# Attention of blocks 1 and 2 done window by window between the products of the block ahead, and weight sums formed in place in two buffers

**Trace summary.** The page is one execution under the profiler, slowest core; times in us unless marked ns, Lnnn a source line. Parts: engine busy times, 40 slices in busy tenths (PEclk is TensorE's granted clock), DMA queues, the critical chain, the costliest instruction groups (busy, mean ns, idle before and its releaser), DMA issues.

```text
span 1106.5 us, 18181 instructions
## 1 busy us (share of the span) xinstructions
PE 1034.0 (93%) x5760; PEld 842.7 (76%) x5760; DVE 811.0 (73%) x1177; ACT 733.2 (66%) x1414; POOL 500.9 (45%) x542
## 2 busy tenths in 40 slices
PE   6767779998999999999999999999999999999998
PEld 5666667876677888878788888876688888888886
DVE  5678426767966768947669768879778889488783
ACT  4787546647646658756569567766477797577763
POOL 2564358950178950478810665300856303555100
PEclk9998789998999999999999999999999999999999
DMA  9889436677557587656697343376543675433672
GB/s 326 273 268 324 146 109 200 207 227 257 180 179 222 186 292 241 184 181 214 206 302 215 117 155 96 89 245 186 165 141 95 207 239 169 153 97 118 186 219 86
DMA packets 180206, 213.06 MB, mean 193 GB/s; under 512 B 18064, under 2 KB 157328, under 8 KB 180112
## 3 DMA queue, kind: packets, MB, share of 16 engines
q1 hardware_dynamic: 180112, 211.89, 60.9%
HBM read 165.68 MB, written 46.14 MB: 191 GB/s over the span
## 4 chain that ended last, share of the span: by engine, by line
PE 68%; POOL 12%; DVE 7%; issue 5%; DMA 4%; ACT 3%; SPq 0%; ACTq 0%; POOLq 0%; DVEq 0%
PE ps L558 22%; PE ps L559 21%; PE ps L560 21%; POOL wr L751 7%; POOL prob L730 2%; DVE hl L1103 2%; DMA wraw<-in_w 2%; PE ps L528 2%; ACT prob L791 2%; PE ps L540 1%; DVE wr L1023 1%; PE ps L553 1%; DVE s L1092 1%; DMA quarter<-in_w 1%; POOL wsum L742 1%
## 5 line engine op out<-in xcount | busy, mean ns | idle before, releaser
L751 POOL TENSOR_TENSOR wr<-wraw,wr 128x256 fp32r<-128x256 f32 x384 | 355.5, 956 | 442.6 <-ACT wr L829 441.9
L558 PE MATMUL ps<-xs,wr 128*128 128x512 f32 x672 | 265.0, 394 | 13.1 <-POOL wr L751 5.5
L558 PE MATMUL ps<-hl,wr 128*128 128x512 f32 x672 | 265.8, 396 | 12.1 <-DVE hl L1103 10.5
L1103 DVE TENSOR_TENSOR hl<-s,hl 128x512 fp32r<-128x512 f32 x336 | 229.9, 700 | 63.0 <-ACT hl L901 62.1
L559 PE MATMUL ps<-xs,wr 128*128 128x512 f32 x672 | 263.1, 391 | 0.0
L560 PE MATMUL ps<-xs,wr 128*128 128x512 f32 x672 | 263.1, 391 | 0.0
L560 PE MATMUL ps<-hl,wr 128*128 128x512 f32 x672 | 262.6, 391 | 0.0
L559 PE MATMUL ps<-hl,wr 128*128 128x512 f32 x672 | 262.6, 391 | 0.0
L829 ACT CAST wr<-wraw 128x512 fp32r<-128x512 f32 (+1 forms) x356 | 206.0, 594 | 74.5 <-DMA wraw<-w_scr 48.0
L901 ACT CAST hl<-s 128x512 fp32r<-128x512 f32 x336 | 201.4, 619 | 53.3 <-PE ps L560 51.7
L558 PEld LDWEIGHTS ps<-hl,wr 128*128 128x128 f32 x672 | 126.7, 189 | 52.6 <-issue 27.0
(11 more groups left out here) (53 smaller groups left out, 1099.0 us busy)
## 6 DMA issues: line engine op xcount, KB each, us to landing
wraw<-w_scr SPq DMA_DIRECT2D x384, 128.0 KB, 2.9
wraw<-in_w SPq DMA_DIRECT2D x288, 128.0 KB, 2.4
wr<-l_scr SPq DMA_DIRECT2D x192, 128.0 KB, 3.2
quarter<-in_w SPq DMA_DIRECT2D x32, 512.0 KB, 4.8
w_scr<-wsum SPq DMA_DIRECT2D x32, 512.0 KB, 3.5
qk_sb<-in_qk SPq DMA_DIRECT2D x24, 640.0 KB, 7.5
l_scr<-wr SPq DMA_DIRECT2D x96, 128.0 KB, 2.3
v_sb<-in_v SPq DMA_DIRECT2D x24, 384.0 KB, 5.6
```

Of the source, the lines that this page charges most:

```text
L558: pe.matmul(ps, w_hi, x_hi_, start=first, stop=False, skip_group_check=True)
L751: pool.tensor_tensor(wr[:, n % WR, LO, :], wraw[:, n % WR, LO, :], wr[:, n % WR, HI, :].bitcast(F32), ALU.subtract).then_inc(w_lo, 1)
L1103: dve.tensor_tensor(hl[:, m % HR, LO, :], src[:, :], hl[:, m % HR, HI, :].bitcast(F32), ALU.subtract).then_inc(g_lo, 1)
```

**Starting point.**

| what | us |
|---|---|
| median of 3 runs | 1109.72 (1107.66 to 1110.0) |
| the profiled execution's own time | 1108.24 |
| span in its trace | 1106.5 |
| TensorE busy in the span | 1034.0 (93%) |
| VectorE, ScalarE, GpSimd busy | 811.0 (73%), 733.2 (66%), 500.9 (45%) |
| mean granted clock of TensorE | 0.981 of 2.4 GHz |

**Computes.**

```python
# attention in chunks: B 4, H 8, S 768, D 64; chunk 32, 16 keys to the left, 8 to the right, 8 memory keys
for c in range(nc):
    k_full = np.concatenate([mem_k, k[:, :, l_start:r_end]], axis=2)
    v_full = np.concatenate([mem_v, v[:, :, l_start:r_end]], axis=2)
    scores = scale * np.matmul(q_c, k_full.transpose(0, 1, 3, 2))
    scores = scores - np.max(scores, axis=-1, keepdims=True)
    a = np.exp(scores)
    a = a / (np.sum(a, axis=-1, keepdims=True) + 1e-09)
    out[:, :, c_start:c_end] = np.matmul(a, v_full)
x = out.transpose(0, 2, 1, 3).reshape(B * S, H * D)      # 3072 x 512
h = x @ moe_w_in                                          # 512 x 2048
x = (h - np.tanh(h)) @ moe_w_out                          # 2048 x 512
h = x @ moe2_w_in
return (np.maximum(h, 0) + alpha * np.minimum(h, 0)) @ moe2_w_out
```

**Change tried.** Only the eight units of block 0 stay ahead of the products. The 32 windows of blocks 1 and 2 are done one at a time in passes 0 and 1: every third or fourth product, TensorE does the scores of one window, six products later its transposes and one product later its mix, with the steps of the other engines put into their queues in between. They use PSUM banks 6 and 7 (later 0 and 1), so in these two passes Tanh has one bank, and the buffers take two of the 16 weight slots. Exp is now one instruction for a window, after a subtraction of the maximum on VectorE. The x parts of block 0 are made in two halves. Weight-sum jobs work in place in the buffer that was loaded: four buffers for the first jobs, then two in turn; five jobs run beside the attention of block 0, and those of pass 0 follow every sixth product. TensorE's `windows(b, k)` also stands after the products of "y" 1 and "y" 2, and ScalarE, VectorE, GpSimd and the DMA queue have theirs.

```diff
-QR, VR, PR = 5, 4, 4
+QR, VR, PR = 8, 5, 4
...
-WR = 16
+WR = 14
...
-SUM = {5: 0, 6: 1, 7: 2, 3: 3}
+SUM = {6: 0, 3: 1, 5: 2, 7: 3}
...
+BU = TB // (2 * QB)
+BW = TB // QB
+
+UNIT_ORDER = (0, 4, 1, 5, 2, 6, 3, 7)
...
-JOB_ORDER = (0, 1, 2, 8, 9, 10, 3, 4, 5, 6, 7, 11, 12, 13, 14, 15, *range(16, JOBS))
-JOBS0 = 6
+JOBS0 = 5
...
+def job_after(b, k):
+
+    if b == 0 and k >= 2 and (k - 2) % 6 == 0 and JOBS0 + (k - 2) // 6 < 2 * PB:
+        return JOBS0 + (k - 2) // 6
+    if 0 < b < NB and k % 7 == 3 and k // 7 < PB:
+        return PB * (b + 1) + k // 7
     return None
...
+def job_slot(s):
+
+    return (s, 1) if s < JOBS0 - 1 else (JOBS0 - 1 + s % 2, (s - JOBS0 + 1) // 2 + 1)
...
+def window_at(b, v):
+
+    return 50 * v // (BW - 1) if b == 0 else 8 + 48 * v // (BW - 1)
+
+
+def windows_due(b, k, lag):
+
+    if b + 1 >= NB:
+        return []
+    return [BW * b + v for v in range(BW) if window_at(b, v) + lag == k]
...
+EXP_LAG, SUM_LAG, DIV_LAG, TURN_LAG, MIX_LAG = 1, 2, 3, 6, 7
+
+LATE = 48
...
+def th_bank(b, p, rc):
+
+    if b + 1 < NB:
+        return 0
     n = {"11": max(3 * p - 1, 0), "22": 3 * p + 1, "12": 3 * p + 3}[rc]
     return n % 2 if n < 3 * PB - 3 else 0
...
             def store_job(s):
-                for t in (2, 3, 4):
-                    sp.wait_ge(job_sum[t], s + 1)
-                sp.dma_start(w_scr[JOB_ORDER[s], :, :, :].rearrange("t p c -> p t c"), wsum[:, :, :])\
-                    .then_inc(job_stored, 16)
+                n, _ = job_slot(s)
+                sp.wait_ge(job_sum, 4 * (s + 1))
+                sp.dma_start(w_scr[s, :, :, :].rearrange("t p c -> p t c"), quarters[n][:, :, :])\
+                    .then_inc(job_stored[n], 16)
...
+            def window_scores(b, v, k):
+
+                pe.wait_ge(wqk_in[v % 2], 16 * (v // 2 + 1))
+                pe.wait_ge(w_masked, v)
+                if v % BW == 0 and b > 0:
+                    pe.wait_ge(y_taken[4], 2 * b)
+                if k >= LATE:
+                    pe.wait_ge(g21_ready, PB * b + PB - 1)
+                for n in range(PAIRS):
+                    for h in range(0, 128, D):
+                        q0 = QW * n
+                        mm = pe.matmul(ws_ps[k >= LATE][h:h + QB, KEYS * n:KEYS * n + KEYS], wqk[h:h + D, v % 2, q0:q0 + QB],
+                                       wqk[h:h + D, v % 2, q0 + QB:q0 + QW], start=True, stop=True)
+                mm.then_inc(ws_done, 1)
+
+            def window_turn(b, v, k):
+                pe.wait_ge(w_prob, v + 1)
+                pe.wait_ge(wx_taken, v)
+                if v % BW == 0 and b > 0:
+                    pe.wait_ge(y_taken[4], 2 * b)
+                if k >= LATE:
+                    pe.wait_ge(h12_ready, PB * b + PB - 1)
+                for n in range(PAIRS):
+                    mm = pe.transpose(wo_ps[k >= LATE][0:KEYS, 128 * n:128 * n + 128], wprob[:, v % 3, n, :], ident[:, :])
+                mm.then_inc(wt_done, 1)
+
+            def window_mix(b, w, k):
+                pe.wait_ge(wv_in[w % 2], 16 * (w // 2 + 1))
+                pe.wait_ge(w_probT, w + 1)
+                if k >= LATE:
+                    pe.wait_ge(h12_ready, PB * b + PB - 1)
+                for n in range(PAIRS):
+                    for h in range(0, 128, D):
+                        c0 = 128 * n + h
+                        mm = pe.matmul(wo_ps[k >= LATE][h:h + D, QB * n:QB * n + QB], wv[:, w % 2, c0:c0 + D],
+                                       wprobT[:, n, h:h + QB], start=True, stop=True)
+                mm.then_inc(wo_done, 1)
...
+            def windows(b, k):
+
+                for v in windows_due(b, k, TURN_LAG):
+                    window_turn(b, v, k)
+                for v in windows_due(b, k, MIX_LAG):
+                    window_mix(b, v, k)
+                for v in windows_due(b, k, 0):
+                    window_scores(b, v, k)
...
-            for u in range(NU):
+            pe.wait_ge(ident_ready, 2)
+            for u in range(BU):
                 turn_prob(u)
-                if u + LEAD < NU:
+                if u + LEAD < BU:
                     scores(u + LEAD)
                 mix(u)
-                if u == NU - 3:
-                    pe.wait_ge(masked, masks(NU - 2))
-                    hidden(0, 0, 1)
-                if u == NU - 2:
-                    hidden(0, 0, 5)
-            pe.wait_ge(masked, masks(NU - 1))
-            pe.wait_ge(rcp_ready, NU)
-            pe.wait_ge(probT_ready, NU)
-            pe.wait_ge(x_taken, NU)
-
+            pe.wait_ge(masked, masks(BU - 1))
+            pe.wait_ge(rcp_ready, BU)
+            pe.wait_ge(probT_ready, BU)
+            pe.wait_ge(x_taken, BU)
...
+            hidden(0, 0, 1)
+            hidden(0, 0, 5)
             hidden(0, 0, 2)
             hidden(0, 0, 6)
...
                     hidden(b, p, 7)
+                    windows(b, 7 * p)
                     hidden(b, p + 1, 1)
+                    windows(b, 7 * p + 1)
                     hidden(b, p, 4)
+                    windows(b, 7 * p + 2)
...
             def job_sums(s):
 
-                pool.wait_ge(job_in, 16 * (s + 1))
-                if s >= 1:
-                    pool.wait_ge(job_stored, 16 * s)
-                pool.tensor_tensor(wsum[:, 0, :], quarter[:, 3, :], quarter[:, 2, :], ALU.add).then_inc(job_sum[1], 1)
-                pool.tensor_tensor(wsum[:, 2, :], quarter[:, 0, :], quarter[:, 3, :], ALU.subtract)\
-                    .then_inc(job_sum[3], 1)
-                pool.wait_ge(job_sum[1], s + 1)
-                pool.tensor_tensor(wsum[:, 1, :], wsum[:, 0, :], quarter[:, 0, :], ALU.subtract).then_inc(job_sum[2], 1)
-                pool.wait_ge(job_sum[2], s + 1)
-                pool.tensor_tensor(wsum[:, 3, :], quarter[:, 1, :], wsum[:, 1, :], ALU.subtract)\
-                    .then_inc(job_sum[4], 1)
+                n, count = job_slot(s)
+                a = quarters[n]
+                pool.wait_ge(job_in[n], 16 * count)
+                pool.tensor_tensor(a[:, 2, :], a[:, 3, :], a[:, 2, :], ALU.add).then_inc(job_sum, 1)
+                pool.wait_ge(job_sum, 4 * s + 1)
+                pool.tensor_tensor(a[:, 3, :], a[:, 0, :], a[:, 3, :], ALU.subtract).then_inc(job_sum, 1)
+                pool.wait_ge(job_sum, 4 * s + 2)
+                pool.tensor_tensor(a[:, 0, :], a[:, 2, :], a[:, 0, :], ALU.subtract).then_inc(job_sum, 1)
+                pool.wait_ge(job_sum, 4 * s + 3)
+                pool.tensor_tensor(a[:, 1, :], a[:, 1, :], a[:, 0, :], ALU.subtract).then_inc(job_sum, 1)
 
...
-                if u < LAST_UNIT:
-                    t, c0 = u // 4, 2 * QB * (u % 4)
-                    for c in range(2):
-                        i = ((1, 7), (2, 3))[c][t]
-                        dst = xraw[:, i - 1, LO, :, c0:c0 + 2 * QB].rearrange("p k (w q) -> p k w q", w=2)
-                        a = act.copy(dst, src[:, 2 * c:2 * c + 2, :, :])
-                else:
-                    c, c0 = (u - LAST_UNIT) // 4, 2 * QB * (u % 4)
-                    if c >= 2 and u % 4 == 0:
-                        act.wait_ge(x_stored[c % 2], 16 * (c // 2))
-                    a = act.copy(x_st[c % 2][:, :, c0:c0 + 2 * QB].rearrange("p n (w q) -> p n w q", w=2), src)
+                t, c0 = UNIT_ORDER[u] // 4, 2 * QB * (UNIT_ORDER[u] % 4)
+                for c in range(2):
+                    i = ((1, 7), (2, 3))[c][t]
+                    dst = xraw[:, i - 1, LO, :, c0:c0 + 2 * QB].rearrange("p k (w q) -> p k w q", w=2)
+                    a = act.copy(dst, src[:, 2 * c:2 * c + 2, :, :])
                 a.then_inc(x_taken, 1)
+
+            def window_exp(v):
+                act.wait_ge(w_shifted, v + 1)
+                p = wprob[:, v % 3, :, :]
+                act.activation(p, p, ACT.Exp).then_inc(w_exp, 1)
...
+            def window_take_probT(b, v):
+                act.wait_ge(wt_done, v + 1)
+                act.wait_ge(wo_done, v)
+                k = window_at(b, v % BW) + TURN_LAG
+                act.copy(wprobT[:, :, :], wo_ps[k >= LATE][0:KEYS, :].rearrange("p (n q) -> p n q", n=PAIRS))\
+                    .then_inc(w_probT, 1)
+
+            def window_take_x(b, v):
+                act.wait_ge(wo_done, v + 1)
+                if v >= 4 and v % 2 == 0:
+                    act.wait_ge(wx_stored[v // 2 % 2], 16 * (v // 4))
+                k = window_at(b, v % BW) + MIX_LAG
+                src = wo_ps[k >= LATE][:, 0:PAIRS * QB].rearrange("p (n q) -> p n q", n=PAIRS)
+                c0 = QB * (v % 2)
+                act.copy(wx[:, v // 2 % 2, :, c0:c0 + QB], src).then_inc(wx_taken, 1)
...
             def gate11(b, p):
                 kk = PB * b + p
                 act.wait_ge(h11_ready, kk + 1)
-                if p == 1:
+                if p == 0:
+                    if b >= 1:
+                        act.wait_ge(y_taken[3], 2 * b)
+                elif b + 1 < NB:
+                    act.wait_ge(g22_ready, kk)
+                elif p == 1:
```

(274 more changed lines are left out.)

204 lines of the change are left out of this document (127 added, 77 removed).

**Forecast.** TensorE was taken to bound the product blocks, and the loop of engines around each unit the attention ahead of them. The terms -90 + 68 + 5 - 5 + 7 = -15 us gave 1095 us, range 1074 to 1115.

**After the run.** Slower: a run takes 0.51% more time than it did.

The changed kernel takes 1116.43 us (median of 9 runs, 1115.05 to 1119.49) against 1110.0 us before (9 runs): a ratio of 1.0051, 95% interval 1.003 to 1.0071. It is slower by half a per cent.

The account below looks back on a forecast made before the run.

Parts of the forecast that it names:

- a unit taken out of the front saves 5.62 us: Attention ahead of the products: divisions come 5.62 us a unit, so moving sixteen of 24 units removes 90 us.
- the second half of the x parts: Behind the last unit: half-width subtractions, a short chain of four plus two copies, estimated to add 5 us.
- The price of the windows: Among the products: each moved unit costs 4.24 us of TensorE, 68 us for sixteen; other engines' share can hide.
- entries: Moved attention among the products: 96 pieces, each behind semaphores, cost perhaps 7 us; no row shows that price.
- the weight sums: 249 to 277 us of the old trace, sums late: two buffers and even spacing should give back about 5 us.
- The feared side: Windows: one Tanh bank makes gates alternate ScalarE and VectorE, stalling TensorE about 1 us each, 1127 us; slower: 0.22.
- Exp among Tanh loads no table: Exp of the windows among Tanh: no table loads added; one of 1.28 us appears up to 200 us.

**Why the prediction was wrong.**

It said 15 us less (1095); the kernel became 6.4 us slower (1116.43 against 1110.0). The main cause is VectorE's wait for the load of alpha, 8 KB of factors that are wanted only in pass 3: the change moved this wait from after unit 7 to after unit 2 of the attention. With that line alone moved back the kernel took 1104.93 us, 11.5 us less, and was faster than before (ratio 0.9942).

- **The step that failed: "a unit taken out of the front saves 5.62 us", 90 us for sixteen.** The front is the attention ahead of the products, here measured to the fifth product of pass 0, the first that is not made ahead. The forecast gave the eight units that stay the pace of the old trace, and 5 us for the second half of the x parts (the operands of block 0's products) behind them. In the new trace they ran at 8.74 us a unit, and the front shrank by 62.2 us, not by 85. The old pace held for the old order of VectorE's queue. The change put two things into that queue among the units: the wait for alpha (VectorE idle for 14.66 us from 16 us on), and the first half of the x parts, which waits for a mix and for ScalarE's copies while the next unit's mask stands behind it. In the kernel before, the x parts were made behind units 10 to 20, beside units that have now moved away; the forecast priced only their second half.
- **The two are separate and add up.** The wait alone is worth 11.5 us; the x parts moved behind the last unit alone give 5.3 us (1111.09 us); both together give 16.85 us (1099.58 us), 1.2% under the kernel before, and most of the 21 us by which the forecast missed. Then the last division comes at 53.82 us, close to 13.28 + 7 x 5.62 = 52.6. That the old mean fits so well is in part luck: the same eight units had taken 13.28 to 48.99 us in the kernel before, 5.10 us each. What still misses of the 85 us is 5 us (the front is 80.1 us shorter with both moved): 1.3 us in the units and 3.5 us behind the last of them, where both halves of the x parts and two products that had lain between the last units before now follow one another.
- **Why the wait was long.** The load of alpha is issued last of the first 17 and landed 21.1 us later; issued first it landed after 1.6 us, and the kernel took 1105.52 us, as with the wait moved. The Trainium skill, "DMA: Bandwidth & Descriptors", section "Queues, rings and completion order", says that each DMA engine consumes the descriptors of a row in the order of its ring; the two landing times agree.
- **The price of the windows came out right in total.** Forecast: 68 us of work on TensorE and 7 us of entries (what it costs to start each piece behind its semaphores), less 5 us for the weight sums, 70 us in all. Measured: 73.2 us on passes 0 and 1, of which 69.7 us are TensorE's busy time for the windows. The 68 us are confirmed by that; the entries and the weight sums were measured only together, 3.5 us where the forecast had 2.
- **The weight sums gave little.** The forecast counted 5 us, for the time that TensorE loses in pass 0 while weight sums come late. TensorE's idle time in pass 0 fell from 11.98 to 10.33 us. In the 28 us of pass 0 that the forecast had read it was busy 23.09 us in the old trace, and in the stretch that answers to it 22.88 us in the new one, with the DMA engines at a share of 0.98, and ScalarE's wait for the stored sums there rose from 8.7 to 15.4 us.
- **The feared side did not come from where it was feared.** One PSUM bank for Tanh in place of two was to cost a microsecond a window, 32 us. TensorE's idle time in passes 0 and 1 together grew by 1.4 us, and all that the windows cost beyond TensorE's own work is 73.2 - 69.7 = 3.5 us. The slower time came from the front, which the forecast had taken as the safe part.
- **Exp among Tanh loads no table**, as forecast: the changed kernel, too, has one table load in its whole span, of 1.28 us. The Trainium skill, "ScalarE: Activation LUTs", section "Table sets: the hidden batching unit", lists tanh in the set of exp; the trace agrees.

**What to carry to other kernels.**

When part of a pipelined loop is moved away, the part that stays keeps its pace only if nothing new is put into the queues between its steps: read the new order on every engine, and ask of each wait in it when its data land. The wait for a load that is issued behind many others belongs at the end of the loop, or the load at the head of the queue, however small it is; either gave about 11 us here. Work that prepares the next stage belongs where no step of the loop stands behind it: moved behind the last unit, it brought the last division 9.7 us earlier and cost 2.8 us after it.

**What was not expected of the hardware.**

The cost of issue order for a small transfer: the same 8 KB took 1.6, 12.5 or 21.1 us to land, behind none, ten or sixteen other loads. And a stalled front runs slower in its own right: in the changed kernel, with TensorE busy 11.76 of 28 us, its granted clock was 0.50 from 56 to 84 us, and the eight transposes of a unit took 1.94 us there (at 57.18 us) against 1.08 us ten microseconds before, at a granted 0.96. With the wait for alpha and the first half of the x parts both moved out of the units, the granted clock was 0.80 over the same stretch with 18.97 of 28 us busy:

```profile
56.00:84.00 28.00, 18.97 (x123) 14.81 (x122) 19.22 (x33) 16.79 (x32) 6.68 (x9) 0.80 0.23 67
```

The products begin within that stretch in the second case (the fifth at 75.54 us), so the two stretches are not the same work.
